# Inverting 16x16 blocks in pairs in step 0 of a chunked delta-rule layer, and splitting its weights in order of use

**Profile.** How to read it: one execution, slowest core, us unless ns; L and a number is a source line. 1 busy time by engine, 2 the same in 40 slices (tenths; PEclk the granted TensorE clock), 3 DMA queues, 4 the chain that set the end, 5 groups by cost and what they waited for, 6 DMA issues and landing times.

```text
span 1035.1 us, 25038 instructions
## 1 busy us (share of the span) xinstructions
PE 1020.3 (99%) x11070; PEld 843.4 (81%) x11070; DVE 586.4 (57%) x1118; ACT 442.9 (43%) x779; POOL 9.9 (1%) x19
## 2 busy tenths in 40 slices
PE   9999999999999999999999999999999999999998
PEld 5598888777777777777888888888888888888886
DVE  6878859778678777943466445244344353343322
ACT  7754644645545544553576433232232232232221
POOL 1000000000000000000000000000000000000000
PEclk9999999999999999999999999999999999999999
DMA  9203025013212402301502230210110110110101
GB/s 331 92 27 161 3 61 175 5 34 108 99 33 67 140 3 56 101 3 33 184 31 63 91 133 1 61 42 12 50 41 31 31 41 1 31 41 1 31 1 31
DMA packets 33371, 64.13 MB, mean 62 GB/s; under 512 B 3632, under 2 KB 21936, under 8 KB 31856
## 3 DMA queue, kind: packets, MB, share of 16 engines
q1 hardware_dynamic: 32816, 61.75, 19.0%
q10 hardware_dynamic: 448, 0.79, 0.3%
HBM read 49.12 MB, written 13.41 MB: 60 GB/s over the span
## 4 chain that ended last, share of the span: by engine, by line
PE 90%; DVE 4%; ACT 2%; DMA 2%; issue 1%; SPq 0%; ACTq 0%; DVEq 0%
PE bank L828 21%; PE hps L1492 19%; PE acc L1510 19%; PE acc L856 10%; PE hps L828 7%; PE hps L856 4%; PE acc L1538 2%; PE bank L1399 1%; PE bank L1418 1%; PE bank L1426 1%; PE bank L1370 1%; PE bank L1444 1%; PE bank L1461 1%; PE bank L1358 1%; DVE outer L1190 1%
## 5 line engine op out<-in xcount | busy, mean ns | idle before, releaser
L730 ACT ACTIVATE g<-bank 128x512 f32<-128x512 f32 x72 | 43.1, 599 | 241.0 <-PE bank L828 120.7
L1492 PE MATMUL hps<-xh,w1h 128*128 128x512 f32 (+1 forms) x336 | 127.7, 380 | 2.2 <-DVE g L1302 2.1
L1510 PE MATMUL acc<-g1h,w2h 128*128 128x512 f32 (+1 forms) x336 | 127.1, 378 | 0.4 <-issue 0.4
L1492 PE MATMUL hps<-xl,w1h 128*128 128x512 f32 (+1 forms) x336 | 122.0, 363 | 0.0
L1510 PE MATMUL acc<-g1l,w2h 128*128 128x512 f32 (+1 forms) x336 | 121.8, 363 | 0.0
L1510 PE MATMUL acc<-g1h,w2l 128*128 128x512 f32 (+1 forms) x336 | 121.8, 362 | 0.0
L1492 PE MATMUL hps<-xh,w1l 128*128 128x512 f32 (+1 forms) x336 | 121.8, 362 | 0.0
L1106 ACT ACTIVATE g1h<-g 128x512 fp32r<-128x512 f32 (+1 forms) x112 | 63.9, 571 | 128.5 <-DVE g L1302 114.7
L1097 ACT ACTIVATE g<-hps,half_c 128x512 f32<-128x512 f32 (+1 forms) x112 | 69.5, 621 | 68.1 <-PE hps L1492 66.8
L1310 DVE TENSOR_TENSOR g1l<-g,g1h 128x512 fp32r<-128x512 f32 (+1 forms) x112 | 68.4, 611 | 48.8 <-ACT g1h L1106 48.5
L1302 DVE SCALAR_TENSOR_TENSOR g<-hps,g 128x512 f32<-128x512 f32 (+1 forms) x112 | 68.2, 609 | 41.1 <-ACT g L1100 40.6
(11 more groups left out here) (239 smaller groups left out, 2033.3 us busy)
## 6 DMA issues: line engine op xcount, KB each, us to landing
kqT<-kq SPq DMA_DIRECT2D x11, 1024.0 KB, 7.3
v_in<-v SPq DMA_DIRECT2D x6, 768.0 KB, 5.4
k_in<-k SPq DMA_DIRECT2D x6, 768.0 KB, 5.5
x2d<-x2s SPq DMA_DIRECT2D x18, 256.0 KB, 5.5
x2t<-x2d SPq DMA_DIRECT2D x6, 768.0 KB, 5.1
y<-y_t SPq DMA_DIRECT2D x44, 96.0 KB, 2.2
x2d<-prob SPq DMA_DIRECT2D x20, 192.0 KB, 2.9
v_in<-x2d SPq DMA_DIRECT2D x10, 384.0 KB, 3.3
```

The costliest lines, as they stand in the source:

```text
L730: act.activation(silu[:, f % 2, :], gps[f % 2][:, :], ACT.Silu).then_inc(e_silu, 1)
L1492: last = pe.matmul(hps[f % 2][:, 0:WIDTH[n]], wt[:, kk, P * f:P * f + P], xx[:, kk, COLS[n]], start=(kk == 0 and e == 0), stop=(kk == KD - ...
L1510: last = pe.matmul(acc[j][:, 0:WIDTH[n]], wt[:, f, P * j:P * j + P], gg[:, f % 2, 0:WIDTH[n]], start=(f == 0 and e == 0), stop=(f == NF1 - ...
```

**Old kernel.**

| of the kernel before | value |
|---|---|
| median of 3 runs | 1037.85 us |
| the profiled execution: time / span in the trace | 1036.92 us / 1035.1 us |
| TensorE matmul busy | 1020.3 us (99%) |
| VectorE busy | 586.4 us (57%) |
| ScalarE busy | 442.9 us (43%) |
| granted TensorE clock, mean | 0.999 |
| first network, w_in matmuls (L1492) in the stretches 50 to 60, ..., 150 to 160 us | 32, 21, 36, 27, 36, 42, 23, 12, 15, 18, 36 |
| VectorE busy in 70 to 80, 80 to 90, 90 to 100, 100 to 110 us | 8.25, 8.24, 9.76, 9.21 us |
| TensorE busy in 0 to 10, 10 to 20, ..., 130 to 140 us | 7.88, 10.00, 10.00, 9.29, 9.61, 10.00, 10.00, 9.95, 8.56, 10.00, 9.93, 9.37, 8.52, 8.66 us |

**Computes.**

```python
for t in range(S):                       # batch 4, 8 heads, S = 768, D = 48
    kt, vt, bt = k_n[:, :, t], v[:, :, t], beta[:, :, t, None]      # k_n: keys of length 1
    y[:, :, t] = einsum('bhd,bhde->bhe', q[:, :, t], state)
    v_old = einsum('bhde,bhd->bhe', state, kt)
    state = state + bt[..., None] * einsum('bhd,bhe->bhde', kt, vt - v_old)
x = y as (3072, 384)
h = x @ w_in                             # 384 -> 2048
g = where(h >= 1, h, where(h <= -1, 0, (h + 1) ** 2 / 4))
x = g @ w_out                            # 2048 -> 384
xn = x / sqrt(mean(x * x) + 1e-6) * rms_g
out = (silu(xn @ w_gate) * (xn @ w_val)) @ w_out2                   # 384 -> 1536 -> 384
```

**Modification.**

- In step 0 alone VectorE substitutes in 16x16 blocks, two of each 32x32 block in one operation, in 15 steps. TensorE joins them to 32x32 inverses in both orientations (units ZA and XA: 64 and 128 small matmuls for each half), ScalarE copies ZA's result, VectorE adds XA's two results with a mask.
- The chunks of weights are ordered by use (a quarter of w_in, then a quarter of w_out, and so on) and land in the place of the low parts and not in a staging buffer. Pieces 0 to 10 are summed by TensorE as before; pieces 11 to 23 are one VectorE subtraction each, piece 11 at the end of step 0, the others in tile 0, together with ScalarE's last four high parts. The waits for all weights become waits for the quarter used.
- In tiles 0 and 1 two blocks of 128 hidden columns share one bank, so the activation works on 128x512 and not on 128x256, in half as many operations; the number and width of the matmuls stay.
- Step 1's inversion is spread over the first 60% of tiles 0 and 1, GK of step 1 comes after the inversion of step 0, and the warming matmuls at the start are 5 for 6 large ones and no short ones.

```diff
-NSTAGE = 4
-INV = BLK - 1
+SUB = BLK // 2
+JOINED = 1
...
+def sharing(n):
+    return T // WIDTH[n]
+def before(n):
+    return sum(NF1 // sharing(m) for m in range(n))
+def group(n, f):
+    return before(n) + f // sharing(n)
+GROUPS = before(TILES)
+MEMBERS = [(n, range(f, f + sharing(n))) for n in range(TILES) for f in range(0, NF1, sharing(n))]
+def ends_group(n, f):
+    return (f + 1) % sharing(n) == 0
+def in_bank(n, f):
+    return slice(WIDTH[n] * (f % sharing(n)), WIDTH[n] * (f % sharing(n)) + WIDTH[n])
...
+    for g in range(before(n), before(n + 1)):
+        fs = MEMBERS[g][1]
+        for f in fs:
+            out.append(("h0", n, f))
+            if f == fs[0] and g:
+                out.append(("gh", MEMBERS[g - 1][0], MEMBERS[g - 1][1][-1]))
+            out.append(("h1", n, f))
+            if f == fs[0] and g:
+                out.append(("gl", MEMBERS[g - 1][0], MEMBERS[g - 1][1][-1]))
+            out.append(("h", n, f))
+        if g >= 2:
+            out += [(kind, MEMBERS[g - 2][0], f) for f in MEMBERS[g - 2][1] for kind in ("o0", "o1", "o")]
+        if n and g == before(n) + 1:
             out += [("x2", n - 1, j) for j in range(KD)]
-        out += [("g", n, f)]
-    return [u for u in out if u[1] >= 0]
+        out += [("g", n, fs[-1])]
...
+def inv_steps(c):
+    return (SUB if joined(c) else BLK) - 1
 def inversion(c):
     out = [(("trh", c, n), 10) for n in range(2)] + [(("nrm", c, 0), 14), (("sys", c, 0), 13)]
-    out += [(("inv", c, s), 4 + (BLK - 1 - s) * (s + 1) // 48) for s in range(INV)]
+    out += [(("inv", c, s), 6 if joined(c) else 4 + (BLK - 1 - s) * (s + 1) // 48) for s in range(inv_steps(c))]
...
+    out = [(kind, c, hf) for kind in ("ZA", "XA") for hf in range(HALVES)] if joined(c) else []
+    out += [(kind, c, hf) for kind in ("up", "Z", "X") for hf in range(HALVES)]
...
-BESIDE = 20
+NSUM = 11
...
+    beside = {0: piece(3) + low(0) + hi(2), 1: low(1), 2: piece(4) + low(2), 3: low(3), 4: piece(5) + [("GR", 0, 1)], 5: hi(3) + low(4),
+              6: [("GR", 0, 3)] + low(5), 7: [("GQ", 0, 0)], 8: piece(6), 9: low(6), 10: piece(7), 11: low(7), 12: piece(8), 13: low(8),
+              14: piece(9) + low(9)}
...
-    out += low(18) + low(19) + [("ft", 0, 0), ("Z", 0, 0), ("ZE", 0, 0), ("up", 0, 0), ("xd", 0, 0), ("upb", 0, 0)] + piece(20)
-    out += [("X", 0, 0), ("vn", 0, 0), ("XB", 0, 0), ("GQE", 0, 0)] + low(20) + low(21) + piece(21) + [("U", 0, 0), ("vn", 0, 1)]
-    out += piece(22) + low(22) + [("PU", 0, 0), ("first", 0, 23)] + [("XT", 0, n) for n in range(KD)] + [("rest", 0, 23)]
-    out += [("XE", 0, n) for n in range(KD)] + low(23) + [("GE", 1, 3)]
+            out += beside.get(e[2], [])
+    out += [("ft", 0, 0), ("ZA", 0, 0), ("ZA", 0, 1), ("xd", 0, 0)] + piece(10) + [("vn", 0, 0), ("XA", 0, 0)] + low(10)
+    out += [("up", 0, 0), ("upb", 0, 0), ("Z", 0, 0), ("GK", 1, 0), ("ZE", 0, 0), ("GQE", 0, 0), ("ZAE", 0, 1)]
+    out += [("X", 0, 0), ("XB", 0, 0), ("GK", 1, 1), ("GE", 1, 0), ("U", 0, 0), ("XA", 0, 1), ("PU", 0, 0), ("vn", 0, 1)]
+    out += [("XT", 0, n) for n in range(KD)] + [("lo", 0, NSUM)] + [("XE", 0, n) for n in range(KD)]
+    out += [("GE", 1, 1), ("GE", 1, 3), ("GE", 1, 2), ("XAE", 0, 1)]
     return out, inversion(1)
+def late_split():
+    return [(8 + 10 * m, ("hi", 0, 4 + m)) for m in range(4)] + [(15 + 4 * m, ("lo", 0, NSUM + 1 + m)) for m in range(NPIECE - NSUM - 1)]
...
+            w1r = sb("w1_raw", [P, KD, F1], F32, raw1)
         w1l = sb("w1l", [P, KD, F1], F32R)
...
-                if n < NCHUNK // 2:
-                    return t1[:, :, 512 * n:512 * n + 512]
-                return t2[:, 4 * (n - 4):4 * (n - 4) + 4, :]
-            def w_piece(t1, t2, n, j):
-                if n < NCHUNK // 2:
-                    return t1[:, j, 512 * n:512 * n + 512]
-                f0 = SPLIT * (n - NCHUNK // 2) + 512 * j
+                m = n // 2
+                if n % 2 == 0:
+                    return t1[:, :, 512 * m:512 * m + 512]
+                return t2[:, 4 * m:4 * m + 4, :]
...
+            def w_ready(pe, n):
+                done = PIECES * (n + 1)
+                pe.wait_ge(s_wl, min(done, NSUM))
+                if done > NSUM:
+                    pe.wait_ge(s_wd, done - NSUM)
...
+                    for n in range(4):
                         load_w(n)
                     load_kq(0, (1,))
                     load_v(0)
-                    sp.wait_ge(s_wl, PIECES * (NSTAGE + 1))
+                    load_kq(1, (0,))
+                    load_w(4)
                     load_k(0)
+                    for n in range(5, NCHUNK):
+                        load_w(n)
+                    load_kq(1, (1,))
...
+                        elif kind == "ZA" and (c, hf) != (0, 1) or kind == "ZAE":
+                            u = ("ZA", c, hf)
+                            act.wait_ge(p_za, half(c, hf))
+                            act.activation(za_of(c, hf), bank_of(u)[:, :].rearrange("p (i t) -> p i t", t=BLK), ACT.Copy).then_inc(s_za, 1)
...
+                            if joined(c):
+                                n, w = SUB - 1 - s, s + 1
+                                tmp = outer[:, 0:2 * n * w].rearrange("p (b t c) -> p b t c", b=2, c=w)
+                                rows = both(inv[:, s + 1:SUB, 0:w])
+                                dve.wait_ge(s_inv, N_INV[c] + 2 + 2 * s)
+                                dve.tensor_tensor(tmp, both(sysm[:, s, s + 1:SUB]).unsqueeze(3).to_broadcast([P, 2, n, w]),
+                                                  both(inv[:, s:s + 1, 0:w]).to_broadcast([P, 2, n, w]), ALU.mult).then_inc(s_inv, 1)
+                                dve.wait_ge(s_inv, N_INV[c] + 2 + 2 * s + 1)
+                                dve.tensor_tensor(rows, rows, tmp, ALU.subtract).then_inc(s_inv, 1)
+                                return
...
+                        elif kind == ("XA" if c or not q else "XAE"):
+                            u = ("XA", c, q)
+                            part = tt[:, NPAIR * q:NPAIR * q + NPAIR, BLK + SUB:C]
+                            dve.wait_ge(p_xa if y_apart(u) else p_ya, half(c, q))
+                            if (c, q) == (0, 0):
+                                dve.wait_ge(s_mask, N_MASK)
+                            dve.scalar_tensor_tensor(out=part, in0=joining(u, 0), scalar=not_lower[:, 0:1], in1=part, op0=ALU.mult,
+                                                     op1=ALU.add).then_inc(s_xa, 1)
+                            part = xd[:, NPAIR * q:NPAIR * q + NPAIR, 0:SUB]
+                            dve.wait_ge(p_ya, half(c, q))
+                            dve.scalar_tensor_tensor(out=part, in0=joining(u, 1), scalar=not_upper[:, 0:1], in1=part, op0=ALU.mult,
+                                                     op1=ALU.add).then_inc(s_ya, 1)
                         elif kind == "vn":
...
+                        if kind == "lo":
+                            dve.wait_ge(s_wh, p // PIECES + 1)
+                            low = w_piece(w1l, w2l, p)
+                            dve.tensor_tensor(low, w_piece(w1r, w2r, p), w_piece(w1h, w2h, p).bitcast(F32), ALU.subtract).then_inc(s_wd, 1)
...
+                            dve.scalar_tensor_tensor(out=g1[:, g % 2, :], in0=hps[g % 2][:, :], scalar=1.0,
+                                                     in1=g1[:, g % 2, :], op0=ALU.max, op1=ALU.min).then_inc(s_g, 1)
...
+                        elif kind == "ZA":
+                            pe.wait_ge(s_ft, N_FT * c + 1)
+                            for j in range(NPAIR):
+                                for m, b in BY_ROW_M:
+                                    r, i = block_rows(m, b), NPAIR * hf + j
+                                    last = pe.matmul(bank_of(u)[r, BLK * j:BLK * j + BLK], gram[c % 2][r, i, BLK:C], tt[r, i, BLK:C],
+                                                     start=True, stop=True)
+                            last.then_inc(p_za, 1)
+                        elif kind == "XA":
+                            pe.wait_ge(s_za, half(c, hf))
+                            pe.wait_ge(s_ft, N_FT * c + 2)
+                            for j in range(NPAIR):
+                                for m, b in BY_ROW_M:
+                                    r, i = block_rows(m, b), NPAIR * hf + j
+                                    last = pe.matmul(bank_of(u)[r, SUB * j:SUB * j + SUB], xd[r, i, :], za_of(c, hf)[r, j, SUB:BLK],
+                                                     start=True, stop=True)
+                            last.then_inc(p_xa, 1)
+                            for j in range(NPAIR):
+                                for m, b in BY_ROW_M:
+                                    r, i, o = block_rows(m, b), NPAIR * hf + j, SUB * (NPAIR + j)
+                                    last = pe.matmul(bank_of(u, y_apart(u))[r, o:o + SUB], za_of(c, hf)[r, j, :], xd[r, i, 0:SUB],
+                                                     start=True, stop=True)
```

(109 more changed lines are left out.)

164 lines of the change are left out of this document (68 added, 96 removed), and 3 rows, old and new, of the table FIRST.

**Effect.** Slower: a run takes 2.3% more time than it did.

| | before | after |
|---|---|---|
| median (range, runs) | 1037.80 us (1036.77 to 1038.32, 4) | 1061.76 us (1060.05 to 1063.53, 4) |
| profiled execution: span | 1035.1 us | 1058.8 us |
| first w_in matmul | 49.79 us | 63.10 us |
| VectorE starts on tile 2's input | 157.12 us | 178.87 us |
| mean granted TensorE clock | 0.999 | 0.978 |

The ratio is 1.0232 with a 95% interval of 1.0210 to 1.0254: slower by 24 us, where 12 us faster was forecast. Of the 23.7 us between the spans 13.6 us lie ahead of VectorE's start on tile 0's input (63.17 us for 49.57), 8.2 us between the input of tile 0 and that of tile 2 (178.87 - 63.17 = 115.7 us for 157.12 - 49.57 = 107.55 us), and 2 us behind.

A forecast was written before the change was run, and what follows sets the result against it. TensorE bounds the kernel, so front time moves the end one for one: VectorE's chain (15 - 4) and TensorE's work (14 - 4.5) give 10 to 11 us, plus 1.5 us of recovered stalls: 1025.5 us, between 1021.5 and 1031.5.

The forecast's parts named there:

- What was removed: At the front: substitution in 15 paired steps about 8.3 us, 15 us less on VectorE; 13 of 24 pieces leave TensorE, 14 us.
- A paired activation operation: Tiles 0 and 1: about 0.68 us where two took 0.84, giving back about 5 us over 32 pairs.
- Thirteen weight pieces: At the front: thirteen of 24 weight pieces leave TensorE, 14 us less work there.
- the price of the joining: Behind step 0's inversion: 4 us added on the chain, about 4.5 us of TensorE's time in all.
- The second step that failed: Tiles 0 and 1: TensorE's work unchanged, doubled groups better hide a late VectorE, 1.5 us of stalls recovered.
- VectorE in tile 0: Tiles 0 and 1: 12 more subtractions cost VectorE 8 us, paired activations give back about 5 us.
- the strongest way to the other side: Tile 0: work queued ahead of the activation; if TensorE waits about 13 us in tiles 0 and 1, 1040 us.
- the saving of 15 us on VectorE: At the front: substitution in 16x16 blocks takes about 8.3 us instead of 23.4, 15 us less.

**Why the prediction was wrong.**

**The main cause.** The joining of 16x16 blocks adds 384 small matmuls, 1536 TensorE instructions or six refills of 256, in one dense stretch behind the inversion. TensorE runs through 256 such instructions in 1.3 us, and the next 256 come 3.5 to 4 us after the last: in the changed kernel eight instruction packets came between 28 and 60.5 us, about 3.5 to 4 us apart. The same 384 matmuls put alone, as dead work, into the kernel before made it 23.5 us slower (1061.41 us; the changed kernel takes 1061.76), half of them 12.5 us; and the changed kernel with the joining made of a few large matmuls, all waits kept, took 1043.83 us, 18 us less.

**What was removed was right.** The substitution was to shrink from 23.4 to 8.3 us; it took 22.35 - 13.73 = 8.6 us. A paired activation operation was put at 0.68 us and took 0.69. Thirteen weight pieces did leave TensorE.

**The step that failed first** is the price of the joining: 4 us on the chain behind the inversion and about 4.5 us of TensorE's work in all, with the first w_in matmul near 39 us. I costed small matmuls by their array time, and never asked how fast the instructions come. With the joining in place TensorE stood 12 us on "issue" ahead of the first w_in matmul (5.2, 1.8, 1.6, 1.4, 1.1 and three shorter ones), and that matmul came at 63.1 us. With a few large matmuls in the joining it came at 44.5 us, still 5.5 us late, 2.9 us of it one refill that came late. The array time was mis-sized too: 128 records (64 matmuls) of 32x32 took 1.29 us at full clock, six such groups 7.7 us by that (an estimate), and at the slow clock the 16 wide matmuls of the joining took as long as the 32 wide ones, 1.91 and 1.93 us for 128 records. The trace of the kernel before had the sign: "issue" waits of 0.25 and 1.15 us, at 130.8 and 144.5 us, in the middle of a group of small matmuls, each 2.1 to 2.4 us after the start of an instruction packet. That they are short there because w_in and w_out matmuls stand between the groups is my reading, not a test.

**The clock and the loads are lesser parts of the front.** The granted clock fell to 1.2 GHz within the 5.24 us hole and stayed there until 73 us. While TensorE waits for refills it costs next to nothing: in the burst of 384 dead matmuls 256 instructions took 3.7 us from start to start where the array needed 1.3 us, and 3.45 to 4.0 us where it needed 1.9. It counts from 63.1 us on, 10 us of w_in matmuls and attention work at half speed, so at most 5 us. That the weights were still loading made the first hole 5.2 us long; with the last loads put off it was 2.5 us, and the kernel took 1059.71 us, 2 us less.

**The second step that failed** is that tiles 0 and 1 would keep TensorE's pace and even give back 1.5 us. They took 8.2 us longer. TensorE's waits that the profile lists in that stretch add up to 12.6 us, for 6.0 us before. How the 8.2 us divide is not shown, but three parts stand in the traces.

The first is VectorE in tile 0, whose sum I had right and whose place I had wrong: the saving of paired activations is spread over both tiles, while the 12 subtractions of 0.6 to 0.69 us all fall in tile 0, between 82 and 110 us, together with step 1's inversion, where VectorE has a fixed order and the activation stands in it. Stretches of the changed kernel (PE first, VectorE third):

```profile
100.00:110.00 10.00, 7.41 (x114) 6.82 (x112) 9.02 (x20) 1.85 (x3) 0.00 (x0) 1.00 0.47 197
110.00:120.00 10.00, 7.50 (x115) 7.26 (x116) 9.62 (x23) 3.69 (x6) 0.00 (x0) 1.00 0.01 2
```

VectorE is full and TensorE stands for a quarter of the time; in the kernel before TensorE was busy 9.93 and 9.37 us there. I had named this queue as the strongest way to the other side, if TensorE waited 13 us for it: with the large matmuls in the joining, taking the 12 subtractions from VectorE as well gave 3.8 us (1040.00 us for 1043.83).

The second is one wait of 3.42 us in the joining of step 1, which the profile calls "issue" and which is no refill, since no instruction packet starts between 131.5 and 138 us. The changed kernel there, VectorE, ScalarE and TensorE:

```profile
132.07 2.42 DVE L1326 COPY tt<-tt 32x512 f32<-32x512 f32 x4
134.52 0.69 DVE L1393 SCALAR_TENSOR_TENSOR g<-hps,g 128x512 f32<-128x512 f32 x1
135.25 0.63 ACT L1164 ACTIVATE g1h<-g 128x512 fp32r<-128x512 f32 x1 [3.87 <-DVE g L1393]
136.16 0.77 ACT L1106 ACTIVATE gram<-bank 32x256 f32<-32x256 f32 x2
137.02 0.74 PE L1509 MATMUL bank<-gram,sysm 32*32 32x32 f32 x64 [3.42 <-issue]
```

TensorE's matmul reads what ScalarE copies until 136.93 us; ScalarE does that copy behind its part of the activation, which waits for VectorE's part, which stands behind 4.5 us of transposes and copies. The same wait was 3.4 us long with the large matmuls in the joining, and 2.0 us with the subtractions gone too; the longest wait of the kernel before in its tiles 0 and 1 was 1.15 us.

The third is the clock, the up to 5 us from 63.1 to 73 us. But with the large matmuls in the joining the clock was full from 41 to 95 us, and the two tiles still took 114.7 us for 115.7, with falls of the clock behind these waits instead (from 95 and from 115 us on).

**What stays open.** With the joining made of a few large matmuls and the 12 subtractions off VectorE the kernel still took 1040.0 us (1.0031, 1.0015 to 1.0046), and its two tiles 111.5 us for 107.55, while the front was 3.7 us ahead. Its clock was below full in five of the nine stretches of 10 us between 40 and 130 us (0.84, 0.85, 0.88, 0.67, 0.94), where the kernel before had it full, and the 2.0 us wait for ScalarE's copy is in it; what either is worth was not tried. So even without the added refills the saving of 15 us on VectorE would not have come through in full.

**What to carry to other kernels.**

Count instructions, not only array time, when work moves from VectorE to many tiny matmuls: here a 32x32 4-byte matmul is 4 instructions, 64 of them a refill, and a dense run of them costs 3.5 to 4 us per 256 instructions, three times what the array needs. Put such work beside large matmuls, where the refill is hidden, and off the chain that everything waits for: 380 of them spread out so cost 11.8 us, and 384 in one burst 23.5. Then look for the copy that a long queue of an engine holds back: one copy of ScalarE, queued behind an activation that waited for VectorE, kept TensorE waiting for 3.4 us. And a saving spread over a phase does not pay for a cost that is bunched at its start on an engine that is already full.

**What was not expected of the hardware.**

- TensorE's instructions come in packets of 16 KB, 256 instructions, visible as one queue of the page (87 packets before, 93 with 384 small matmuls more, 90 with 192 more). In a dense run they came 3.45 to 4.0 us apart with the DMA engines idle, and TensorE went on 2.3 to 2.9 us after a packet's start, about 1.3 us after its end in the one worked out here. The next packet started only 1.1 us after that.
- A hole of that kind stands in the profile as "issue", in the middle of a group of equal matmuls, with no releaser. Not every "issue" is one: the 3.42 us at 133.6 us ended with a copy of ScalarE, and no packet was near.
- Data loads lengthen it: 5.24 us with the DMA engines full, 2.5 us at the same place with the last loads put off.
- The clock falls in such stretches: in the changed kernel to 1.2 GHz at about 32 us, in the first long hole, and back at 73 us, with w_in matmuls and attention work since 63 us. In the mean it was 1.000 with small matmuls spread out and 0.988 with them in one burst.
- 20 small matmuls between two large ones cost 0.68 us, 1.7 times their share of a burst at full clock (128 records in 1.29 us are 0.40 us for their 40).
